# Splitting expert weights on VectorE in pieces instead of on GpSimd

### Which function is being tuned?

```python
X = np.fft.rfft(x, axis=1); y = np.fft.irfft(X * F, n=2496, axis=1)   # x: 4 x 2496 x 256
# first layer: logits x @ w_gate, 8 experts, capacity N // E, pairs taken in descending order
for idx in np.argsort(-logits.flatten()):
    tok, e = idx // E, idx % E
    if assigned[tok] >= 0 or counts[e] >= cap: continue
    assigned[tok] = e; counts[e] += 1
for e in range(E):
    out[mask_e] = np.maximum(x[mask_e] @ w1[e], 0.0) @ w2[e]          # 256 -> 1024 -> 256
# second layer: cosine logits / tau, argmax, softmax weight
for e in range(E):
    out[mask_e] = gate_w[mask_e, None] * (np.maximum(x[mask_e] @ w1b[e], 0.0) @ w2b[e])
```

### What does the change do?

DVE makes the low halves straight from the stage buffer (stage times scale minus high half). In the greedy stage it does so in 64 half chunks of 128 x 512, 13 in each of the phases 2 to 6, one between a round's compare and its mask; these five phases are written out instead of looped. ACT makes a high half in one operation. The turned w2 has its own buffer, loaded by GpSimd's queue from the start of the stage, and PE makes the gate products of one expert after each phase and of the last behind them. A weight load waits for the low halves of its stage buffer. In pass one DVE makes a chunk's low half between `x_factor` and `x_low`, and the last five chunks are made at the end of the pass instead of in the second slot table.

```diff
@@ greedy_owner
-            weights.turned_loads(sp, ins["moe_w2_turned"])
...
         @block.gpsimd
         def _(pool):
-            weights.split_low(pool, 0)
+            weights.turned_loads(pool, ins["moe_w2_turned"])
             weights.gate_low(pool)
...
+            def phase_and_gate(i):
+                phase(i)
+                weights.gate_products(pe, i, gate_w, psq)
...
-            with pe.Fori(SCALED_AFTER, GATED_AFTER) as i:
-                phase(i)
-            with pe.Fori(GATED_AFTER, E - 1) as i:
-                phase(i)
-                for s in range(2):
-                    weights.gate_products(pe, 2 * (i - GATED_AFTER) + s, s, gate_w, psq)
+            with pe.Fori(SCALED_AFTER, E - 1) as i:
+                phase_and_gate(i)
+            weights.gate_products(pe, E - 1, gate_w, psq)
...
+            def split(h):
+                weights.low(dve, 0, h // 8, h // 2 % 4, h % 2)
...
                                            ALU.subtract, ALU.is_ge).then_inc(compared, 1)
+                    for h in islice(halves, 1):
+                        split(h)
                     dve.wait_ge(crossed, i * CROSSES + (r + 1))
...
+                for h in halves:
+                    split(h)
                 dve.wait_ge(total, i + 1)
...
-            with dve.Fori(SCALED_AFTER, E - 1) as i:
-                phase(i)
+            PER_PHASE = -(-8 * E // (E - 1 - SCALED_AFTER))
+            for n in range(E - 1 - SCALED_AFTER):
+                phase(SCALED_AFTER + n, range(PER_PHASE * n, min(PER_PHASE * (n + 1), 8 * E)))
+            dve.wait_ge(weights.low_done, 8 * E)
@@ slot_table
-            if weights:
-                weights.split_loads(sp, 1, REFILLED // 2 + 2)
...
-                weights.split_high(act, 1, REFILLED)
...
-                weights.split_low(pool, 1, REFILLED)
@@ SplitWeights
-        self.scaled = [sb(f"scaled{s}", [P, F]) for s in range(2)]
+        self.turned = sb("turned", [P, 2 * F])
...
         for e in range(E):
+            if e:
+                eng.wait_ge(self.gate_made, e)
+            eng.dma_start(self.turned[:, :].rearrange("p (k f) -> p k f", k=2),
+                          turned[e].rearrange("(k p) f -> p k f", p=P)).then_inc(self.turned_in, 16)
...
-                sp.wait_ge(self.stage_scaled, 2 * (2 * E * round_ + m - 1))
+            else:
+                sp.wait_ge(self.low_done, 4 * (2 * E * round_ + m - 1))
...
+        self.nc.scalar.activation(self.place(e, k, 0), self.staged(k), ACT.Copy, scale=self.factor(round_, k // 2)).then_inc(self.high_done, 1)
...
+        js = slice(0, F // D) if h is None else slice(h * F // D // 2, (h + 1) * F // D // 2)
+        self.nc.vector.scalar_tensor_tensor(self.place(e, k, 1)[:, js, :], self.staged(k)[:, js, :], self.factor(round_, k // 2),
+                                            self.place(e, k, 0)[:, js, :], ALU.mult, ALU.subtract).then_inc(self.low_done, 2 if h is None else 1)
@@ experts_pass
-                weights.split_loads(sp, 1, 0, REFILLED // 2 + 2)
+                weights.split_loads(sp, 1)
...
-                if chunk:
-                    weights.low(pool, 1, *chunk)
                 scatter(p - 1, s)
...
             pipelined(act, body)
+            if refill:
+                act.wait_ge(down_done, Q * NT)
+                weights.split_high(act, 1, REFILLED)
...
                 x_factor(p + 1, s)
+                if chunk:
+                    weights.low(dve, 1, *chunk)
                 x_low(p + 1, s)
 
             pipelined(dve, body)
+            if refill:
+                weights.split_low(dve, 1, REFILLED)
```

More of the change, by code:

```diff
@@ L3 @@
 from contextlib import ExitStack
+from itertools import islice
 import numpy as np
@@ L587, in greedy_owner @@
         SCALED_AFTER = 2
-        GATED_AFTER = E - 1 - E // 2
         @block.sync
@@ L686, in best_open, with phase @@
                 step(V.tensor_scalar(pick[:, :], pick[:, :], -1.0, None, ALU.add))
-            def phase(i):
+            def split(h):
+                weights.low(dve, 0, h // 8, h // 2 % 4, h % 2)
+            def phase(i, halves=()):
                 step.restart()
+                halves = iter(halves)
                 def cross(r, k, n):
@@ L793, in _, with slot_table @@
             step(V.tensor_tensor(owner[:, :, :], over_c(prt), over_e(home), ALU.is_equal))
-def slot_table(nc, name, owner, C, T, shift, ident_plus, values, tri, iota, table, idx, experts, weights=None):
+def slot_table(nc, name, owner, C, T, shift, ident_plus, values, tri, iota, table, idx, experts):
     H, RING = E // 2, 8
@@ L840, in _ @@
                 sp.dma_start(adj[:, :], shift).then_inc(const_in, 16)
-            if weights:
-                weights.split_loads(sp, 1, REFILLED // 2 + 2)
-        if weights:
-            @block.scalar
-            def _(act):
-                weights.split_high(act, 1, REFILLED)
-            @block.gpsimd
-            def _(pool):
-                weights.split_low(pool, 1, REFILLED)
         @block.tensor
@@ L957, in __init__ @@
         self.scanned, self.high_done, self.low_done = sem("scanned"), sem("weight_high"), sem("weight_low")
-        self.stage_scaled, self.scales_ok = sem("stage_scaled"), sem("scales_ok")
+        self.scales_ok, self.turned_in = sem("scales_ok"), sem("turned_in")
         self.gate_made, self.gate_scaled = sem("gate_made"), sem("gate_scaled")
@@ L1000, in before, with turned_loads, gate_products @@
     def before(self, round_):
-        return self.scans + (2 * E + E) * round_
-    def turned_loads(self, sp, turned):
+        return self.scans + 2 * E * round_
+    def turned_loads(self, eng, turned):
         for e in range(E):
[L1007 to L1017, removed]
+            if e:
+                eng.wait_ge(self.gate_made, e)
+            eng.dma_start(self.turned[:, :].rearrange("p (k f) -> p k f", k=2),
+                          turned[e].rearrange("(k p) f -> p k f", p=P)).then_inc(self.turned_in, 16)
+    def gate_products(self, pe, e, gate_w, out):
+        pe.wait_ge(self.turned_in, 16 * e + 16)
         for j in range(F // P):
@@ L1020, in gate_products @@
                 last = self.nc.tensor.matmul(out[:, bass.ds(e, 1), j, :].rearrange("p o e -> p (o e)"),
-                                             self.stage[s][:, k * F + j * P:k * F + (j + 1) * P], gate_w[:, k, :],
+                                             self.turned[:, k * F + j * P:k * F + (j + 1) * P], gate_w[:, k, :],
                                              start=(k == 0), stop=(k == 1))
@@ L1026, in gate_high @@
         act.wait_ge(self.gate_made, E)
-        c = 2 * 2 * E
-        act.wait_ge(self.low_done, c)
-        self.nc.scalar.activation(self.scaled[0][:, 0:E * F // P * E], out[:, :, :, :].rearrange("p e j g -> p (e j g)"), ACT.Copy,
+        self.nc.scalar.activation(self.turned[:, 0:E * F // P * E], out[:, :, :, :].rearrange("p e j g -> p (e j g)"), ACT.Copy,
                                   scale=self.factor(0, 1)).then_inc(self.gate_scaled, 1)
@@ L1039, in gate_part @@
     def gate_part(self):
-        return self.scaled[0][:, 0:E * F // P * E].rearrange("p (k g) -> p k g", g=E)
+        return self.turned[:, 0:E * F // P * E].rearrange("p (k g) -> p k g", g=E)
     def gate_place(self, part):
@@ L1048, in split_loads, with staged, low @@
                 sp.wait_ge(self.scanned, self.scans)
-            elif m >= 2:
-                sp.wait_ge(self.stage_scaled, 2 * (2 * E * round_ + m - 1))
+            else:
+                sp.wait_ge(self.low_done, 4 * (2 * E * round_ + m - 1))
             self.load(sp, self.before(round_) + m, round_, m)
     def high(self, act, round_, e, k):
-        c = 2 * 2 * E * round_ + 4 * e + k
[L1056 to L1068, removed]
+        act.wait_ge(self.stage_in[k // 2], 16 * (self.before(round_) // 2 + e + 1))
+        self.nc.scalar.activation(self.place(e, k, 0), self.staged(k), ACT.Copy, scale=self.factor(round_, k // 2)).then_inc(self.high_done, 1)
+    def staged(self, k):
+        return self.stage[k // 2][:, k % 2 * F:(k % 2 + 1) * F].rearrange("p (k d) -> p k d", d=D)
+    def low(self, dve, round_, e, k, h=None):
+        c = 2 * 2 * E * round_ + 4 * e + k
+        dve.wait_ge(self.high_done, c + 1)
+        js = slice(0, F // D) if h is None else slice(h * F // D // 2, (h + 1) * F // D // 2)
+        self.nc.vector.scalar_tensor_tensor(self.place(e, k, 1)[:, js, :], self.staged(k)[:, js, :], self.factor(round_, k // 2),
+                                            self.place(e, k, 0)[:, js, :], ALU.mult, ALU.subtract).then_inc(self.low_done, 2 if h is None else 1)
     def split_high(self, act, round_, start=0):
@@ L1072, in split_high, with split_low @@
             self.high(act, round_, c // 4, c % 4)
-    def split_low(self, pool, round_, start=0):
+    def split_low(self, dve, round_, start=0):
         for c in range(start, 2 * 2 * E):
-            self.low(pool, round_, c // 4, c % 4)
```

(5 more changed lines are left out.)

### Where does the old version spend its time?

How to read it: one execution, slowest core, us unless ns; L and a number is a source line. 1 busy time by engine, 2 the same in 40 slices (tenths; PEclk the granted TensorE clock), 3 DMA queues, 4 the chain that set the end, 5 groups by cost and what they waited for, 6 DMA issues and landing times. The chain is left out here.

```text
span 1978.7 us, 36809 instructions
## 1 busy us (share of the span) xinstructions
PE 1466.6 (74%) x11346; PEld 1184.6 (60%) x11347; DVE 1094.9 (55%) x2608; ACT 663.9 (34%) x781; POOL 587.4 (30%) x640
## 2 busy tenths in 40 slices
PE   1659969322125445479999999991769999999997
PEld 0223347312114344478888888880459999999996
DVE  0124313466776556675666666656955555555553
ACT  0111112355940000004445656563024444444442
POOL 1000000000940000013445777754024444444442
PEclk8779989555555555559999999996889999999999
DMA  9755466587630011011111222321001111111100
GB/s 188 240 180 190 169 190 234 177 302 276 215 128 22 21 42 42 3 53 38 48 46 64 92 87 91 107 80 55 0 25 47 48 47 45 43 41 46 42 29 4
DMA packets 81433, 187.99 MB, mean 95 GB/s; under 512 B 11391, under 2 KB 46870, under 8 KB 79570
## 3 DMA queue, kind: packets, MB, share of 16 engines
q1 hardware_dynamic: 63842, 140.77, 21.5%
q0 software_dynamic: 17536, 46.48, 7.7%
HBM read 137.66 MB, written 53.74 MB: 97 GB/s over the span
## 5 line engine op out<-in xcount | busy, mean ns | idle before, releaser
L1318 PE MATMUL two_psh<-two_xT,up_high 128*128 128x256 f16 x1472 | 360.4, 275 | 0.9 <-DVE two_xT L1445 0.9
L1335 PE MATMUL two_psy<-down_high,two_hT 128*128 x1472 | 360.1, 273 | 0.8 <-DVE two_hT L1436 0.8
L1335 PE MATMUL one_psy<-down_high,one_hT 128*128 (+1 forms) x1280 | 317.0, 276 | 0.7 <-DVE one_hT L1436 0.7
L1318 PE MATMUL one_psh<-one_xT,up_high 128*128 128x256 f16 x1280 | 315.6, 275 | 0.8 <-DVE one_xT L1445 0.8
L1067 POOL TENSOR_TENSOR up_low<-scaled,up_high 128x1024 f16<-128x1024 f32 (+1 forms) x32 | 69.4, 2169 | 505.1 <-ACT up_high L1062 504.9
L623 PE MATMUL greedy_psx<-greedy_reached,greedy_best_open 128*88 128x77 bf16 (+1 forms) x672 | 67.6, 272 | 186.7 <-DVE greedy_reached L694 186.7
L1318 PE MATMUL two_psh<-two_xT,up_low 128*128 128x256 f16 x736 | 201.9, 274 | 0.0
L1335 PE MATMUL two_psy<-down_low,two_hT 128*128 x736 | 200.6, 273 | 0.0
L1335 PE MATMUL one_psy<-down_low,one_hT 128*128 (+1 forms) x640 | 176.6, 276 | 0.0
L1318 PE MATMUL one_psh<-one_xT,up_low 128*128 128x256 f16 x640 | 175.9, 275 | 0.0
L623 PEld LDWEIGHTS greedy_psx<-greedy_reached,greedy_best_open 128*88 128x88 bf16 x672 | 55.6, 187 | 194.3 <-DVE greedy_reached L694 194.3
(11 more groups left out here) (269 smaller groups left out, 2821.1 us busy)
## 6 DMA issues: line engine op xcount, KB each, us to landing
stage<-in_moe_w SPq DMA_DIRECT2D x64, 1024.0 KB, 5.0
zr<-z_scratch SPq DMA_DIRECT2D x20, 512.0 KB, 3.8
u_scratch<-ut SPq DMA_DIRECT2D x20, 512.0 KB, 2.8
z_scratch<-zt SPq DMA_DIRECT2D x21, 480.0 KB
uc<-u_scratch SPq DMA_DIRECT2D x21, 480.0 KB
xt<-in_x SPq DMA_DIRECT2D x21, 468.0 KB
y_scratch<-yt SPq DMA_DIRECT2D x21, 468.0 KB
stage<-in_moe_w_turned SPq DMA_DIRECT2D x8, 1024.0 KB, 4.9
```

The source lines that it names most:

```text
L1318: last = nc.tensor.matmul(psh[:, j, :], weights.up[a][:, bass.ds(e, 1), k * F + j * P:k * F + (j + 1) * P].rearrange("p o f -> p (o f)"), ...
L1335: last = nc.tensor.matmul(psy[:, q, 0:W], hT[s][:, a, j, q * P:(q + 1) * P], weights.down[b][:, bass.ds(e, 1), j, 0:W], start=(j == 0 and ...
```

### How long did it take before?

| | us |
|---|---|
| median of three runs | 1981.85 (1980.35 to 1984.1) |
| profiled execution, time / span | 1980.57 / 1978.7 |
| busy PE / DVE / ACT / POOL | 1466.6 / 1094.9 / 663.9 / 587.4 |
| one low half on POOL, 128x1024 | 2.17 (up) |
| 1 MB weight load, issue to landing | 5.0 |
| DVE's last instruction of the greedy stage ends | 813.5 |
| ACT's last instruction of the scan ends | 488.1 |

### What was expected?

The prediction took DVE's serial chain to bound the greedy stage and PE to limit pass one. Its terms, -30.2 + 2.5 - 4.8 + 3 + 2.5 - 3.5 = -30.5 us, gave about 1951 us; it forecast 1950, range 1941 to 1961.

### Did it help?

The kernel now needs 1.2% less time.

The changed kernel takes 1957.52 us (median of 4 runs, 1954.87 to 1959.78) beside 1981.1 us for the kernel before: a ratio of 0.9879, 95% interval 0.986 to 0.9898, or 23.6 us less. The profiled execution has a span of 1956.5 us, 22.2 us under the one of before.

The account below looks back on a forecast made before the run.

Parts of the forecast that it names:

- the main term: Greedy stage, phase in which GpSimd makes the low halves: with GpSimd out, its extra 30.2 us should go.
- Hiding the pieces in the wait for PE: Greedy stage: DVE's 0.75 us pieces fit almost wholly into its 0.90 us wait for PE; 2.5 us back.
- The end of the stage: Behind the greedy stage's last phase: one expert's gate products left, so DVE ends the stage; 4.8 us less.
- The scan: Start of the greedy stage: two turned w2 loads among the DMA-bound scan loads, ending just ahead of DVE; +3 us.
- The end of pass one: Last five chunks made in the open there, over the scatter that ended the pass: about +2.5 us.
- the second slot table: Second slot table loses its GpSimd disturbance: about -3.5 us.

### Why was the prediction right on the direction and 7.5 us off on the size?

The forecast was 1950 us, in a range of 1941 to 1961; the kernel took 1957.52 us, against 1981.1 us before. The direction and the main term were right, and one term had the wrong sign.

**The main cause.** GpSimd's subtractions stretched DVE's instructions in the one phase of the greedy stage in which they ran, and DVE is that stage's serial chain. With GpSimd out, this phase fell from 87.1 to 56.5 us; 30.2 us were forecast. With nothing changed in the old kernel but that ACT wrote something where GpSimd had made the low halves, the kernel fell from 1979.54 to 1949.52 us and the phase to 56.9 us, with ACT busier than before (53.84 of 57 us). The mean compare of 616 columns fell from 2229 to 860 ns, which is 15.1 us over the eleven of the phase; the rest of the 30 us lies in shorter instructions, such as a shift of 128x88 values that fell from 2.01 to 0.21 us. So it was neither the loads nor ACT.

The Trainium skill, in "SBUF — State Buffer", section "SBUF: two separate sides", says that DVE and GpSimd arbitrate for a shared pair of ports, that whoever starts first holds it for the whole instruction, and that this concerns DVE instructions in a two-port mode, or with two SBUF inputs beside a GpSimd instruction that reads SBUF. The trace agrees: beside GpSimd's 2.12 us subtractions the compare, which reads two tensors in SBUF (the on-chip memory of the engines' operands), took 2.16 us, while the mask, which reads one there and one of PE's results in PSUM, kept its 0.24 us. The shift reads one tensor in SBUF and was stretched too; no run here shows in which mode it ran.

**Hiding the pieces in the wait for PE: right, and better than allowed for.** 2.5 us were set aside for what would not fit into the wait; the four phases that had been quiet became shorter instead, 56.5 us each, and 1.6 us in all. A piece takes the 0.75 us that was estimated, and of the 0.90 us wait 0.24 us are left. With the pieces moved ahead of the compare, out of that wait, each phase takes 64.4 us and the kernel 1995.94 us, more than before the change. What had not been counted is that a phase written out loses the 0.6 us with which the loop began.

**The end of the stage: the step that failed.** The prediction said that one expert's gate products would be left behind the last phase and that the tail, from there to the first instruction of the slot table, would shrink by 4.8 us. It grew by 5.9 us, from 16.4 to 22.4. Two things were misread in the diff. There are seven phases and eight experts, one after each phase and the eighth behind them, so two are left, 7.0 us each, as before. And the turned w2 has one buffer instead of the two stage buffers, so the eighth load can start only when the seventh expert's products are done: PE waited 5.75 us for it. With a separate buffer for the last expert, loaded earlier, the tail was 16.2 us and the kernel took 1950.7 us; with that expert's products also moved ahead of the last phase, so that one was left, the tail was 10.8 us and the kernel took 1943.9 us. The 10.7 us between forecast and outcome of this term are more than the whole miss, because the phases came out about 4.5 us better than forecast: errors of opposite sign kept the time near the forecast.

**The scan: too small, and in part for another reason.** +3 us were forecast for two turned loads among the DMA-bound scan loads. The start and the first two phases together grew by 6.4 us, in two parts. The first phase starts 3.15 us later; with the first turned load held back until the constants were in, it started 8.6 us after the first constant, about as before (8.34). And behind the second phase DVE waits 3.58 us (0.21 before). The prediction looked to the loads for this, but what ended last there is the second expert's gate product, which the change puts ahead of the product of the sums on PE: it ends 2.1 us after the scan, and in three further runs with this order the wait was again 3.58 or 3.59 us, though the scan ended 1.4 to 3.6 us ahead of that product. The loads do lengthen the scan: it ended 125.6 us after the first constant instead of 120.1, and 120.7 with all turned loads held back until it was over. Putting the product of the sums first did not win the wait back: with that and the first load held back, the scan became the limit, 129.1 us in a single execution, and the stretch from the first constant to the norm that is taken from the sums was 129.8 us, against 128.4 in the changed kernel and 121.8 before. Why two loads cost 9 us there and 5.5 us in the changed kernel stays open.

**The end of pass one and the second slot table: right.** The last five chunks in the open cost 2.2 us (2.5 forecast), and the slot table without GpSimd beside it gained 3.9 us (3.5 forecast): three DVE instructions there, two casts and a copy, took 4.75 us beside GpSimd's subtractions and 0.89 us without them. These two rest on the traces alone; no run took them apart.

### What carries over to other kernels?

When an engine off the critical path works beside a serial chain on DVE, compare the duration of one and the same DVE instruction with and without it before counting that work as free; here 70 us of GpSimd work cost 30 us of DVE's chain. Moving it onto the critical engine itself was cheaper, because each piece (0.75 us) was cut to fit a wait (0.90 us) that the chain had anyway; the same pieces outside the wait cost 0.66 us each. When a buffer is taken from two to one, count how many consumers stand behind the last hiding place: load and use then run in turn there.

### What did the runs show of the hardware?

Not expected: two 1 MB loads from GpSimd's queue that lay inside the scan of 1 MB loads put off its end by 5.5 us in the changed kernel (4.0 to 6.0 us in three further runs of the same order) and by 9 us in the one execution in which the first of them was held back behind the constants. The scan itself runs at 3.6 us a load (32 in about 116.6 us, from its first issue at 371.4 us to 488.1). On that stretch DMA was busy for 0.84 of the time before the change, so the loads had little room to give. The wait of 0.60 to 0.64 us at the head of a looped phase on DVE disappeared when the phases were written out, and DVE's waits in those phases are all for PE. Beside GpSimd's subtractions even DVE instructions that take 0.2 us alone took about 2 us: the shift of 128x88 values 2.01, a cast of 128x128 values 1.93.
